# Serving the experts in rising order of their load, with a buffer for every tile of selected rows

## The chip, the cores and the metric

The kernel runs on one core of a Trainium2 chip. The core has five engines that run their own instruction queues: TensorE (PE, matrix products into PSUM; PEld is its weight load), VectorE (DVE), ScalarE (ACT), GpSimd (POOL) and SyncE (SP, which here only issues DMA transfers). The metric is the time of one execution on the device, in microseconds (us).

## The reference, cut to what matters

```python
def _attn_ref(q, k, v, f):           # 2 x 8 heads, 576 tokens, 64 wide
    scores = scale * np.matmul(q, k.transpose(0, 1, 3, 2))
    decay = cum[:, :, :, None] - cum[:, :, None, :]    # cumsum of log f
    scores = np.where(causal, -1000000000.0, scores + decay)
    ...
    return np.matmul(attn, v)

def _moe_ref(x, w_gate, w1, w2, capacity):   # 1152 tokens x 512, 8 experts, capacity 288
    expert_idx = np.argmax(x @ w_gate, axis=1)
    for i in range(N):
        e = expert_idx[i]
        if counts[e] < capacity:
            disp[e, counts[e]] = x[i]
            pos[i] = counts[e]; counts[e] += 1; keep[i] = True
    h = np.maximum(np.einsum('ecd,edf->ecf', disp, w1), 0.0)    # 512 -> 1024
    y = np.einsum('ecf,efd->ecd', h, w2)                         # 1024 -> 512
    out[i] = gate_w[i] * y[expert_idx[i], pos[i]]                # where keep[i]

def _moe2_ref(x, w_in, w_out):       # dense: 512 -> 2048 -> 512
    h = x @ w_in
    g = np.where(pos, h, np.where(neg, 0.0, (h + beta) ** 2 / (4.0 * beta)))
    return g @ w_out
```

The three parts follow each other: attention, eight experts to which every token is routed by its largest logit, and a dense layer on the result.

## The kernel before

Each engine has its program written out by hand; semaphores join them. Nothing is scheduled at run time except the order of the experts, which the kernel works out from the data.

**Precision.** An operand of a product is held as a high part and a low part (what the high part leaves over), both in a reduced float32 form (fp32r). A product of x and a weight is made of three: hi·hi, lo·hi and hi·lo, summed in PSUM. So every piece of weights or activations is "cut": ScalarE writes the high part (`cut_hi` L285, `cut_x_hi` L957), VectorE the low part by a subtraction (`cut_lo` L294, `cut_x_lo` L1314).

**Routing.** After attention the tokens lie in ten tiles of up to 128 rows (`TILES`). VectorE computes the gate, the one-hot choice and, with ten small products on TensorE (L697 to L703), the running count of every expert. The first expert's tokens take a short way: `sel[:, i]` (L1205, `compare`) is a 0/1 matrix of 128 rows x 288 places for tile i, `sx[:, i]` holds the tile's scaled rows as a high part (ScalarE, `select_hi` L928) and a low part (VectorE, `select_lo` L1261), and TensorE multiplies the two (`select`, L706 to L717), four products of 288 columns for a part of a tile, so 80 in all. The sum is expert 0's x, transposed, which ScalarE and VectorE cut into `xe` (L949, L1291). `sx` has `SXR` = 6 buffers, so `select_hi(6)` and later ones wait for TensorE (`sx_used`); TensorE takes the low part of tile i only after the high part of tile i + `SLAG` (4). VectorE makes four `sel` tiles, then works out where each token goes in the sorted order (L1230 to L1255, "the placing chain"), then alternates `select_lo` and the other six `compare`.

All other tokens go through DRAM: ScalarE scales the rows (`scaled_rows` L934) between its `select_hi`, GpSimd scatters each of the ten tiles to `x_scratch` in sorted order (L466), SyncE loads nine tiles of sorted rows (`x_sorted`, L399), and TensorE transposes them into `x_t` in the second half of expert 0 (`sorted_t` L726, at places given by `SORT_AT`). After its low parts VectorE computes the order of the experts and their first rows (L1277 to L1288, "the order chain").

**Turns.** Expert 0 is turn 0. Experts 1 to 7 take turns 1 to 7 sorted by their kept counts; `key`, `tie` and `ahead` (L1232, L449, L1235) make the rank. A turn's width is fixed when the program is built: the largest of seven counts may be 288, the r-th largest at most N // r:

```python
WIDTH = [CAP] + [min(CAP, N // r) for r in range(1, E)]   # 288 288 288 288 288 230 192 164
WIDE = 6
```

A turn has a first half (512 to 1024: eight tiles `m` of four steps) and a second half (1024 to 512: 32 steps), so 64 products. A turn of at most `WIDTH[WIDE]` = 192 columns takes hi times the high and the low part of x as one matmul of twice the width, and lo times the high part as another (`expert_product` L737); the two halves of the wide result lie side by side in PSUM and ScalarE (`h_add` L990, `y_add` L978) and VectorE (L1306, L1332) add them. Wider turns take three matmuls into one place.

**What paces the weights.** Each expert's weights come in four loads of 1 MB ("chunks" 4e to 4e+3: two of w1, two of w2) through three stage buffers (`load_chunk` L248; SyncE issues them in order, each after the chunk three before it has been cut). In turn e the second pair is cut during the first half (`W2_CUTS`), the first pair of the next turn at the end of the turn, after `cut_x_hi` and `cut_x_lo` for the next turn. TensorE begins a turn after `xe_lo` and the cut of that turn's second chunk (L785, L786). In tile m = 3 of a turn, VectorE and ScalarE also write out the result of the turn before (`y_high` L969, `y_low` L1324), which the second half waits for (L765).

Of the kernel before, what the change touches and what calls it, by code (L numbers as in the profile page):

```python
# [23 lines left out]
P = 128  # L24
# [11 lines left out]
N = BATCH * S  # L36
DM = HEADS * D
E, FF = 8, 1024
CAP = N // E * 2
WIDTH = [CAP] + [min(CAP, N // r) for r in range(1, E)]  # L40
WIDE = 6
FD = 2048
# [13 lines left out]
ST = N // P  # L56
SXR, SLAG = 6, 4
XW = DM + 4
# [13 lines left out]
def program(nc, q, k, v, f, w_gate, w1, w2, w_in, w_out, out):  # L72
    ctx = ExitStack()
    with ctx:
# [61 lines left out]
        small = sb("small", [P, 16, TILES * E], F32, route)  # L136
        sx = sb("sx", [P, SXR, 2, DM], F32R, route)
        sel = sb("sel", [P, TILES, CAP], F32R, route)
# [11 lines left out]
        hid = sb("hid", [P, KF, 2, CAP], F32R, exp)  # L150
        h_add = sb("h_add", [P, 2, WIDTH[WIDE]], F32, exp)
        y_add = sb("y_add", [P, KD, WIDTH[WIDE]], F32, exp)
        exp.close()
# [39 lines left out]
        gates, places0 = sem("gates"), sem("places0")  # L193
        sel_sb, sx_hi, sx_lo, sx_used = sem("sel_sb"), sem("sx_hi"), sem("sx_lo"), sem("sx_used")
        x0_ps, x0_hi, x0_lo = sem("x0_ps"), sem("x0_hi"), sem("x0_lo")
# [217 lines left out]
        def _(pool):  # L413
# [34 lines left out]
            step(g.tensor_copy(tie[:], erank_i[:]))  # L448
            step(g.memset(tie[:, 0:1], 1.0e6))  # L449
            step(g.memset(erank[64:128, LAST, :], 0.0))  # L450
# [71 lines left out]
        def _(pe):  # L522
# [175 lines left out]
            for d in range(1, TILES):  # L698
                mm(before[:, d * E:], ones_b[:], onehot[:, 0:TILES - d, :].rearrange("p t e -> p (t e)"),
                   start=False, stop=(d == TILES - 1))  # L700
            for t in range(TILES):
# [4 lines left out]
            def select(i, part):  # L706

                pe.wait_ge(sx_hi if part == 0 else sx_lo, i + 1)
                if part == 0:
                    pe.wait_ge(sel_sb, i + 1)  # L710
                for kk in range(KD):
                    last = mm(bank(4 + kk, CAP), sx[:, i % SXR, part, P * kk:P * kk + P], sel[:, i],
                              start=(i == 0 and part == 0), stop=(i == TILES - 1 and part == 1))
                    if i == TILES - 1 and part == 1:
                        last.then_inc(x0_ps, 1)
                if part == 1 and i < TILES - 1:
                    last.then_inc(sx_used, 1)  # L717

            pe.wait_ge(xl_sb, BH)
            for i in range(TILES + SLAG):  # L720
                if i < TILES:
                    select(i, 0)
                if i >= SLAG:
                    select(i - SLAG, 1)

# [11 lines left out]
            def expert_product(b, w, hi, lo, x, first, last):  # L737

                if w <= WIDTH[WIDE]:
                    if last:  # L740
                        mm(bank(b, w), lo, x[:, 0, 0:w], start=False, stop=False)
                    done = mm(bank(b, 2 * w).rearrange("p (r s) -> p r s", r=2), hi, x[:, :, 0:w], start=first, stop=last)
                    return done if last else mm(bank(b, w), lo, x[:, 0, 0:w], start=False, stop=False)
                mm(bank(b, w), hi, x[:, 0, 0:w], start=first, stop=False)  # L744
                mm(bank(b, w), lo, x[:, 0, 0:w], start=False, stop=False)  # L745
                return mm(bank(b, w), hi, x[:, 1, 0:w], start=False, stop=last)  # L746
# [100 lines left out]
        def _(act):  # L847
# [77 lines left out]

            ROWS_AT = {5: [0, 1], 6: [2, 3], 7: [4], 8: [5], 9: [6, 7, 8, 9]}

            def select_hi(i):  # L928
                if i >= SXR:
                    act.wait_ge(sx_used, i - SXR + 1)  # L930
                A.activation(sx[:, i % SXR, 0].rearrange("p (h d) -> p h d", h=HEADS), rows(i), ACT.Copy,
                             scale=small[:, 5, i:i + 1]).then_inc(sx_hi, 1)
# [9 lines left out]
            for i in range(TILES):  # L942
                select_hi(i)
                for r in ROWS_AT.get(i, []):
                    scaled_rows(r)
            act.wait_ge(xr_a, TILES)
# [22 lines left out]
            def y_high(e, m):  # L969

                if e == 0:
                    act.wait_ge(pads, 3)
                else:
                    act.wait_ge(y_lo, e)
                act.wait_ge(y_ps, KD * e + m.stop)
                w = WIDTH[e]
                if e >= WIDE:
                    A.activation(y_add[:, m, 0:w], y_banks[:, m, w:2 * w], ACT.Copy).then_inc(y_part, 1)  # L978
                A.activation(y_t[:, 0, m, window(off[e], e)], y_banks[:, m, 0:w], ACT.Copy).then_inc(y_hi, 1)

            for e in range(E):
                for m in range(KF):
# [3 lines left out]
                    w = WIDTH[e]  # L986
                    if e >= WIDE:
                        if KF * e + m >= KF * WIDE + 2:
                            act.wait_ge(h_lo, KF * e + m - 1)
# [55 lines left out]
        def _(dve):  # L1045
# [181 lines left out]
            dve.wait_ge(places0, 2)  # L1227
            for i in range(4):
                compare(i)
            then(V.tensor_scalar(count, bank(1, E), float(CAP), None, ALU.min))  # L1230
            V.tensor_scalar(capped, before, float(CAP), None, ALU.min).then_inc(r_side, 1)
            then(V.scalar_tensor_tensor(out=key, in0=count, scalar=float(E), in1=tie[:], op0=ALU.mult, op1=ALU.add))  # L1232
            dve.wait_ge(r_side, 1)
            V.reduce_sum(kept_before, by_tile(capped), AX_X).then_inc(r_side, 1)
            then(V.tensor_tensor(ahead, along(key), across(key), ALU.is_gt))  # L1235
            V.scalar_tensor_tensor(out=by_tile(is_kept), in0=by_tile(before), scalar=float(CAP), in1=onehot[:],
# [24 lines left out]
            def select_lo(i):  # L1261
                dve.wait_ge(sx_hi, i + 1)
                V.scalar_tensor_tensor(out=sx[:, i % SXR, 1].rearrange("p (h d) -> p h d", h=HEADS), in0=rows(i),
                                       scalar=small[:, 5, i:i + 1],
                                       in1=sx[:, i % SXR, 0].bitcast(F32).rearrange("p (h d) -> p h d", h=HEADS),
                                       op0=ALU.mult, op1=ALU.subtract).then_inc(sx_lo, 1)

            for i in range(TILES):
                select_lo(i)
                if i + 4 < TILES:  # L1270
                    compare(i + 4)

# [26 lines left out]
            def hidden_lo(i):  # L1299
                m = i % KF  # L1300
                w, sums = WIDTH[i // KF], bank(m % 4, WIDTH[i // KF])
                if i // KF >= WIDE:
                    sums = h_add[:, m % 2, 0:w]
                    dve.wait_ge(h_part, i - KF * WIDE + 1)
                    dve.wait_ge(h_hi, i + 1)
                    V.tensor_tensor(sums, bank(m % 4, w), sums, ALU.add).then_inc(h_sum, 1)  # L1306
                    dve.wait_ge(h_sum, i - KF * WIDE + 1)
                dve.wait_ge(h_hi, i + 1)
# [16 lines left out]
            def y_low(e, m, done):  # L1325
                at, y = window(x_off[e], e), y_banks[:, m, 0:WIDTH[e]]
                if e >= WIDE:
                    y = y_add[:, m, 0:WIDTH[e]]
# [101 lines left out]
```

## Time and profile before

| | before |
|---|---|
| median of 3 runs | 544.44 us (544.41 to 544.74) |
| the profiled execution | 544.83 us, of which the span of its instructions is 543.0 us |
| attention, to the last normalized tile | 0 to about 124 us |
| routing, to expert 0's first product | about 124 to 144.29 us |
| expert 0 with the sorting | 144.29 to 173.81 us |
| turns 1 to 7 | 173.81 to 334.79 us |
| dense layer and output | 334.79 to 543.0 us |

The stages are cut where TensorE starts the first instruction of the next one. The 1.83 us around the span are start and end of the execution.

### The profile page before, as it was taken

To read this page: it belongs to the slowest core of one execution; us is meant where nothing else is said; L and a number is where in the kernel's file an instruction comes from. 1 tells how busy PE (TensorE), PEld (TensorE's weight loads), DVE (VectorE), ACT (ScalarE), POOL (GpSimd) and SP (SyncE) were. 2 spreads that over 40 slices of the span, in tenths; PEclk is the share of its full clock that TensorE was granted. 3 is DMA by queue.
4 is the path that set the end of the run, shared out by engine and by line. 5 is a ranking of instruction groups with operands and counts; after the bars stand their busy time and mean duration, and the time that the engine had idled before them with its cause. 6 is when DMAs were issued, how large, how long until landed. Compare 5 with 4: busy or idle time off the path is not lost. (4 is left out here: it accounts for less than half of the span.)

```text
span 543.0 us, 9084 instructions
## 1 busy us (share of the span) xinstructions
PE 526.6 (97%) x3426; PEld 458.9 (85%) x3426; DVE 315.0 (58%) x649; ACT 284.1 (52%) x573; POOL 36.0 (7%) x53
## 2 busy tenths in 40 slices
PE   8999999997999999999999999999999999999995
PEld 3566666665899999999999998899999999999993
DVE  4556666769564747484846988866444334344441
ACT  4677777754654637373644956755433343334340
POOL 5000000001812000000000000000002000020002
PEclk9899999998999999999999999999999999999998
DMA  5996474100686262644547382453001000010001
GB/s 117 249 281 166 115 209 145 24 1 19 205 285 231 79 233 92 218 153 158 179 159 277 98 276 100 122 149 117 1 0 43 17 2 0 1 58 1 1 0 59
DMA packets 51099, 63.00 MB, mean 116 GB/s; under 512 B 30512, under 2 KB 30544, under 8 KB 51056
## 3 DMA queue, kind: packets, MB, share of 16 engines
q1 hardware_dynamic: 48448, 57.38, 33.7%
q0 software_dynamic: 1520, 4.75, 2.4%
q8 instruction: 27, 0.44, 0.3%
q10 hardware_dynamic: 1088, 0.30, 0.3%
q14 instruction: 16, 0.13, 0.1%
HBM read 57.65 MB, written 4.77 MB: 115 GB/s over the span
## 5 line engine op out<-in xcount | busy, mean ns | idle before, releaser
L299 DVE TENSOR_TENSOR slot<-stage,slot 128x1024 fp32r<-128x1024 f32 x80 | 95.9, 1222 | 17.3 <-ACT slot L292 17.2
L1030 ACT ACTIVATE act_t<-ps,half 128x384 f32<-128x384 f32 x48 | 27.9, 581 | 110.7 <-PE ps L806 110.7
L292 ACT ACTIVATE slot<-stage 128x1024 fp32r<-128x1024 f32 x80 | 82.0, 1053 | 2.8 <-DMA stage<-in_moe_w_out_dram 1.8
L1388 DVE SCALAR_TENSOR_TENSOR act_t<-act_t 128x384 f32<-128x384 f32 x48 | 26.8, 559 | 91.0 <-ACT act_t L1030 91.0
L804 PE MATMUL ps<-y_t,slot 128*128 128x384 f32 x192 | 65.2, 340 | 1.0 <-DVE y_t L1335 1.0
L806 PE MATMUL ps<-y_t,slot 128*128 128x384 f32 x192 | 64.6, 336 | 0.0
L805 PE MATMUL ps<-y_t,slot 128*128 128x384 f32 x192 | 64.4, 336 | 0.0
L991 ACT ACTIVATE hid<-ps 128x288 fp32r<-128x288 f32 (+3 forms) x64 | 24.7, 386 | 64.8 <-PE ps L746 64.1
L815 PE MATMUL ps<-slot,g_t 128*128 128x512 f32 x144 | 56.7, 394 | 0.7 <-DVE g_t L1381 0.7
L744 PE MATMUL ps<-xe,slot 128*128 128x288 f32 (+1 forms) x192 | 55.8, 291 | 0.7 <-DVE xe L1291 0.7
L816 PE MATMUL ps<-slot,g_t 128*128 128x512 f32 x144 | 56.5, 393 | 0.0
L744 PE MATMUL ps<-hid,slot 128*128 128x288 f32 (+1 forms) x192 | 56.2, 293 | 0.0
L817 PE MATMUL ps<-slot,g_t 128*128 128x512 f32 x144 | 56.0, 389 | 0.0
L745 PE MATMUL ps<-hid,slot 128*128 128x288 f32 (+1 forms) x192 | 56.0, 292 | 0.0
L745 PE MATMUL ps<-xe,slot 128*128 128x288 f32 (+1 forms) x192 | 56.0, 292 | 0.0
L746 PE MATMUL ps<-hid,slot 128*128 128x288 f32 (+1 forms) x192 | 55.9, 291 | 0.0
L746 PE MATMUL ps<-xe,slot 128*128 128x288 f32 (+1 forms) x192 | 55.9, 291 | 0.0
L1093 DVE CUSTOM_DVE_ANT_0 sc<-ps,cb 128x128 f32<-128x128 f32 (+4 forms) x72 | 34.9, 518 | 31.2 <-PE ps L554 18.9
L1309 DVE SCALAR_TENSOR_TENSOR hid<-ps,hid 128x288 fp32r<-128x288 f32 (+1 forms) x48 | 21.2, 444 | 40.3 <-ACT hid L991 40.0
L885 ACT ACTIVATE sc<-sc,nmax 128x128 f32<-128x128 f32 (+4 forms) x72 | 41.5, 577 | 1.9 <-DVE nmax L1093 1.9
L804 PEld LDWEIGHTS ps<-y_t,slot 128*128 128x128 f32 x192 | 36.1, 188 | 3.7 <-DVE slot L299 1.2
L805 PEld LDWEIGHTS ps<-y_t,slot 128*128 128x128 f32 x192 | 36.0, 188 | 1.7
(193 smaller groups left out, 1048.1 us busy)
## 6 DMA issues: line engine op xcount, KB each, us to landing
stage<-in_moe_w_dram SPq DMA_DIRECT2D x32, 1024.0 KB, 5.3
cb<-c_scratch SPq DMA_DIRECT2D x7, 576.0 KB, 4.1
stage<-in_moe_w_in_dram SPq DMA_DIRECT2D x6, 512.0 KB, 3.8
stage<-in_moe_w_out_dram SPq DMA_DIRECT2D x6, 512.0 KB, 3.7
x_sorted<-x_scratch SPq DMA_DIRECT2D x9, 258.0 KB, 5.4
q_nat<-in_q_dram SPq DMA_DIRECT2D x16, 128.0 KB, 2.7
v_nat<-in_v_dram SPq DMA_DIRECT2D x16, 128.0 KB, 2.5
cb<-c_scratch SPq DMA_DIRECT2D x14, 144.0 KB, 4.1
```

Of the source, the lines that this page charges most:

```text
L292: nc.scalar.activation(s[:, 0, at], stages[n_buf][:, at], ACT.Copy).then_inc(w_hi, 1)
L299: nc.vector.tensor_tensor(s[:, 1, at], stages[stage_of(g)[0]][:, at], s[:, 0, at].bitcast(F32), ALU.subtract).then_inc(w_lo, 1)
L744: mm(bank(b, w), hi, x[:, 0, 0:w], start=first, stop=False)
L745: mm(bank(b, w), lo, x[:, 0, 0:w], start=False, stop=False)
L746: return mm(bank(b, w), hi, x[:, 1, 0:w], start=False, stop=last)
L804: mm(bank(j % 2, TC), hi, y_t[:, 0, kk, TC * c:TC * c + TC], start=(kk == 0), stop=False)
L805: mm(bank(j % 2, TC), hi, y_t[:, 1, kk, TC * c:TC * c + TC], start=False, stop=False)
L806: last = mm(bank(j % 2, TC), lo, y_t[:, 0, kk, TC * c:TC * c + TC], start=False, stop=(kk == KD - 1))
L815: mm(b, gh, hi, start=(j == 0), stop=False)
L816: mm(b, gh, lo, start=False, stop=False)
L817: return mm(b, gl, hi, start=False, stop=(j == NJ - 1))
L885: A.activation(s, s, ACT.Exp, scale=-1.0, bias=nmax[:, n % 4, hd:hd + 1], accum_out=rowsum[:, p % 2, hd, t:t + 1]).then_inc(exped, 1)
```

## The change

The order of the experts is reversed: `tie` and the comparison of keys are turned round, so that turn 1 is the least loaded of experts 1 to 7 and turn 7 the most loaded. The widths follow: 288, 164, 192, 230, 288, 288, 288, 288. Turns 1, 2 and 3 (`TWICE`) take the doubled form; the turn of 230 columns, which had three matmuls for a product, is new among them (2 x 230 = 460 columns in one matmul). `sx` has ten buffers, `sx_used` is gone, and the three engines do their parts of the routing in straight order: TensorE all high parts and then all low parts; ScalarE all `select_hi` and then all `scaled_rows`; VectorE all ten `compare`, then the placing chain, then all ten `select_lo`. TensorE also gives the running counts free before it makes the totals (`r_ps` counts to 2).

```diff
-WIDTH = [CAP] + [min(CAP, N // r) for r in range(1, E)]
-WIDE = 6
+WIDTH = [CAP] + [min(CAP, N // r) for r in range(E - 1, 0, -1)]
+TWICE = (1, 2, 3)
-SXR, SLAG = 6, 4
-        sx = sb("sx", [P, SXR, 2, DM], F32R, route)
+        sx = sb("sx", [P, TILES, 2, DM], F32R, route)
-            step(g.memset(tie[:, 0:1], 1.0e6))
+            step(g.memset(tie[:, 0:1], -1.0e6))
@@ TensorE
-                mm(before[:, d * E:], ones_b[:], onehot[:, 0:TILES - d, :].rearrange("p t e -> p (t e)"),
-                   start=False, stop=(d == TILES - 1))
+                last = mm(before[:, d * E:], ones_b[:], onehot[:, 0:TILES - d, :].rearrange("p t e -> p (t e)"),
+                          start=False, stop=(d == TILES - 1))
+            last.then_inc(r_ps, 1)
-                if part == 1 and i < TILES - 1:
-                    last.then_inc(sx_used, 1)
-            for i in range(TILES + SLAG):
-                if i < TILES:
-                    select(i, 0)
-                if i >= SLAG:
-                    select(i - SLAG, 1)
+            for part in range(2):
+                for i in range(TILES):
+                    select(i, part)
-                if w <= WIDTH[WIDE]:
+                if w <= WIDTH[TWICE[-1]]:
@@ ScalarE
-            ROWS_AT = {5: [0, 1], 6: [2, 3], 7: [4], 8: [5], 9: [6, 7, 8, 9]}
-                if i >= SXR:
-                    act.wait_ge(sx_used, i - SXR + 1)
-                for r in ROWS_AT.get(i, []):
-                    scaled_rows(r)
+            for i in range(TILES):
+                scaled_rows(i)
-                if e >= WIDE:
+                if e in TWICE:
@@ VectorE
-            for i in range(4):
+            for i in range(TILES):
                 compare(i)
+            dve.wait_ge(r_ps, 2)
-            then(V.tensor_tensor(ahead, along(key), across(key), ALU.is_gt))
+            then(V.tensor_tensor(ahead, along(key), across(key), ALU.is_lt))
             for i in range(TILES):
                 select_lo(i)
-                if i + 4 < TILES:
-                    compare(i + 4)
-                if i // KF >= WIDE: ...
+                if i // KF in TWICE: ...
```

On VectorE, in the routing part before the change, the ten low parts (`sx`) stand after the placing chain (its last row is the rank, `small` of 64 columns), mixed with six `sel`:

```order
L1254 TENSOR_TENSOR dest<-small 128x10
L1255 TENSOR_REDUCE small<-small 128x8
L1263 SCALAR_TENSOR_TENSOR sx<-xl,small,sx 128x512
L1205 TENSOR_SCALAR sel<-slot_f,small 128x288
L1263 SCALAR_TENSOR_TENSOR sx<-xl,small,sx 128x512
L1205 TENSOR_SCALAR sel<-slot_f,small 128x288
...
L1205 TENSOR_SCALAR sel<-slot_f,small 128x288
L1263 SCALAR_TENSOR_TENSOR sx<-xl,small,sx 128x512 x4
L1277 TENSOR_TENSOR small<-small,slot_f 128x64
```

After the change the same place on VectorE reads as below; the row of ten `sel` stands ahead of the placing chain, of which the first and the last two rows are shown:

```order
L1197 TENSOR_SCALAR sel<-slot_f,small 128x288 x10
L1223 TENSOR_SCALAR small<-ps 128x8
...
L1247 TENSOR_TENSOR dest<-small 128x10
L1248 TENSOR_REDUCE small<-small 128x8
L1256 SCALAR_TENSOR_TENSOR sx<-xl,small,sx 128x512 x10
L1268 TENSOR_TENSOR small<-small,slot_f 128x64
```

Six `sel` moved ahead of the placing chain, and the ten low parts follow it with nothing between them.

On ScalarE, before, the scaled rows (`xr`) are put between the last four high parts (`sx`):

```order
L931 ACTIVATE sx<-xl,small 128x512 x6
L938 ACTIVATE xr<-xl,small 128x512 x2
L931 ACTIVATE sx<-xl,small 128x512
L938 ACTIVATE xr<-xl,small 128x512 x2
L931 ACTIVATE sx<-xl,small 128x512
L938 ACTIVATE xr<-xl,small 128x512
...
L938 ACTIVATE xr<-xl,small 128x512 x4
L949 ACTIVATE xe<-ps 128x288 x4
```

After, on ScalarE, from the first high part to expert 0's `xe` and the first hidden tiles:

```order
L923 ACTIVATE sx<-xl,small 128x512 x10
L930 ACTIVATE xr<-xl,small 128x512 x10
L941 ACTIVATE xe<-ps 128x288 x4
L983 ACTIVATE hid<-ps 128x288 x3
```

All high parts moved ahead of all scaled rows.

On VectorE in turn 1, which is 164 columns wide after the change (`h_add` is the sum of the halves, `hid` the low part, `slot` a cut of weights, `y_t` the result of turn 0):

```order
L1297 TENSOR_TENSOR h_add<-ps,h_add 128x164
L1300 SCALAR_TENSOR_TENSOR hid<-h_add,hid 128x164
L298 TENSOR_TENSOR slot<-stage,slot 128x1024
L1297 TENSOR_TENSOR h_add<-ps,h_add 128x164
L1300 SCALAR_TENSOR_TENSOR hid<-h_add,hid 128x164
L1297 TENSOR_TENSOR h_add<-ps,h_add 128x164
L1300 SCALAR_TENSOR_TENSOR hid<-h_add,hid 128x164
L298 TENSOR_TENSOR slot<-stage,slot 128x1024
L1297 TENSOR_TENSOR h_add<-ps,h_add 128x164
L1300 SCALAR_TENSOR_TENSOR hid<-h_add,hid 128x164
L1326 TENSOR_TENSOR y_t<-ps,y_t 128x4x288
```

These rows stood in turn 7 before, where a summed write-out of 768 columns (`y_add`, then `y_t`) took the place of the plain one of 4 x 288.

## Rows read from the trace of the kernel before

**Rows 1.** the page, part 1: busy us (share of the span) xinstructions.

```profile
PE 526.6 (97%) x3426; PEld 458.9 (85%) x3426; DVE 315.0 (58%) x649; ACT 284.1 (52%) x573; POOL 36.0 (7%) x53
```

**Rows 2.** whom TensorE waited for: total us, times, longest.

```profile
PE ps L712 <- DVE sel L1205: 2.4, 1, 2.4
PE ps L804 <- DVE y_t L1335: 1.0, 1, 1.0
```

**Rows 3.** timeline of TensorE, routing: start us, us, instruction, [idle before].

```profile
132.73 10.82 PE L712 MATMUL ps<-sel,sx 128*128 128x288 f32 x64 [2.44 <-DVE sel L1205]
144.29 0.37 PE L744 MATMUL ps<-xe,slot 128*128 128x288 f32 x1 [0.75 <-DVE xe L1291]
```

**Rows 4.** one stretch: us, busy of PE PEld DVE ACT POOL, granted clock, DMA.

```profile
132.65:136.06 3.41, 3.33 (x14) 3.36 (x15) 3.41 (x7) 1.40 (x3) 2.48 (x2) 0.50 0.20 77
```

**Rows 5.** timeline of TensorE: turns 5, 6, 7, dense part, first instructions.

```profile
275.36 0.27 PE L744 MATMUL ps<-xe,slot 128*128 128x230 f32 x1
...
296.79 0.35 PE L742 MATMUL ps<-xe,slot 128*128 128x384 f32 x1
...
315.43 0.39 PE L742 MATMUL ps<-xe,slot 128*128 128x328 f32 x1
...
334.79 0.41 PE L804 MATMUL ps<-y_t,slot 128*128 128x384 f32 x1 [1.03 <-DVE y_t L1335]
```

**Rows 6.** timeline of VectorE in turns 6 and 7.

```profile
298.81 0.36 DVE L1306 TENSOR_TENSOR h_add<-ps,h_add 128x192 f32<-128x192 f32 x1 [4.55 <-ACT hid L991]
...
310.70 4.63 DVE L299 TENSOR_TENSOR slot<-stage,slot 128x1024 fp32r<-128x1024 f32 x4
317.36 0.33 DVE L1306 TENSOR_TENSOR h_add<-ps,h_add 128x164 f32<-128x164 f32 x1 [2.04 <-ACT hid L991]
...
322.40 0.95 DVE L1332 TENSOR_TENSOR y_add<-ps,y_add 128x768 f32<-128x768 f32 x1
323.51 0.96 DVE L1335 TENSOR_TENSOR y_t<-y_add,y_t 128x768 f32 x1 [0.16 <-DVE y_add L1332]
...
327.93 5.97 DVE L299 TENSOR_TENSOR slot<-stage,slot 128x1024 fp32r<-128x1024 f32 x5
```

**Rows 7.** timeline of VectorE in the routing stretch.

```profile
126.94 1.21 DVE L1205 TENSOR_SCALAR sel<-slot_f,small 128x288 fp32r<-128x288 f32 x4
...
131.56 0.74 DVE L1263 SCALAR_TENSOR_TENSOR sx<-xl,small,sx 128x512 fp32r<-128x512 f32 x1
132.22 0.36 DVE L1205 TENSOR_SCALAR sel<-slot_f,small 128x288 fp32r<-128x288 f32 x1
...
140.09 0.75 DVE L1263 SCALAR_TENSOR_TENSOR sx<-xl,small,sx 128x512 fp32r<-128x512 f32 x1 [0.48 <-ACT sx L931]
...
143.69 1.19 DVE L1291 TENSOR_TENSOR xe<-ps,xe 128x288 fp32r<-128x288 f32 x3 [1.64 <-ACT xe L949]
```

**Rows 8.** timeline of ScalarE in the routing stretch.

```profile
126.88 3.79 ACT L931 ACTIVATE sx<-xl,small 128x512 fp32r<-128x512 f32 x6 [1.44 <-DVE small L1202]
...
135.03 0.72 ACT L931 ACTIVATE sx<-xl,small 128x512 fp32r<-128x512 f32 x1 [2.01 <-PE ps L712]
```

**Rows 9.** timeline of GpSimd: scatters of scaled rows.

```profile
133.27 1.18 POOL L466 DMA_INDIRECT x_scratch<-xr,dest  x1 [117.96 <-ACT xr L938]
...
138.25 1.30 POOL L466 DMA_INDIRECT x_scratch<-xr,dest  x1 [0.30 <-ACT xr L938]
...
146.21 0.90 POOL L466 DMA_INDIRECT x_scratch<-xr,dest  x1 [0.30 <-issue]
```

**Rows 10.** timeline of SyncE: loads of sorted rows and expert weights.

```profile
151.31 5.43 SPq L399 DMA_DIRECT2D x_sorted<-x_scratch  x9
156.92 13.19 SPq L255 DMA_DIRECT2D stage<-in_moe_w_dram  x4
```

**Rows 11.** timeline of TensorE: the first transposes of sorted rows.

```profile
158.68 1.03 PE L734 MATMUL ps<-ident,x_sorted 128*128 128x128 f32 x8
```

**Rows 12.** loads of sorted rows (line 399), from issue to landing.

```profile
DMA to landing us min/median/max: 2.8/5.4/6.2
```

## What the change was predicted to do

> **What bounds the kernel now.** The page comes first: TensorE is busy for 97% of the span, no other engine above 58% [rows 1]. So only two kinds of saving count: a gap of TensorE closed, or TensorE's own work made shorter. The waits name the gaps: the largest single one is 2.4 us, the selection of expert 0's rows waiting for VectorE; the next, 1.0 us, lies at the start of the dense part [rows 2]. Then the timeline, stage by stage.
>
> Routing: after the 2.44 us gap 64 selection matmuls take 10.82 us, and expert 0 starts at 144.29 after another 0.75 us [rows 3]. The gap has a second price: in the stretch that begins at its end the granted clock is 0.50, the lower of the two levels (1.2 GHz), for 3.41 us, and 14 matmuls run in it [rows 4]. So this stage is held first by VectorE, then by TensorE itself.
>
> Turns: turn 5 (230 columns) takes 296.79 - 275.36 = 21.43 us, turn 6 (192) 18.64, turn 7 (164) 19.36 with the 1.03 us wait behind it [rows 5]. The narrower turn 7 is not the shorter one. VectorE shows why: in turn 6 its first work comes 2.02 us after TensorE's start (it needs a finished tile), and its last of four cuts ends at 310.70 + 4.63 = 315.33, 0.10 us before turn 7 starts. In turn 7 it starts 1.93 us late and cuts until 333.90 [rows 5, 6]. Doubled turns therefore go at VectorE's pace: start lag plus its work.
>
> **Routing, part by part.** VectorE: an interval between `sel` tiles is (1.21 - 0.37) / 3 = 0.28 us, and a low part holds it for 132.22 - 131.56 = 0.66 us [rows 7]. Six `sel` more stand ahead of the placing chain: 6 x 0.28 = 1.68 us. The first low part moves from 131.56 to 133.24, ten follow each other at 0.66, and the order chain starts at 139.84; before it started 0.66 after 140.09, at 140.75. That is 0.91 us earlier; what goes are pauses: from 131.56 to 140.75 VectorE took 9.19 us for what at these intervals is 10 x 0.66 + 6 x 0.28 = 8.28, the marked 0.48 us wait for ScalarE among them. The order chain took until 143.69 - 1.64 = 142.05, so 1.30 us, and ends now at 141.14. Before, VectorE then idled 1.64 us because TensorE was late; now TensorE has the low parts to come at 0.66 us a tile while outside the slow stretch 50 matmuls took 10.82 - 3.41 = 7.41 [rows 3, 4], at most 0.59 for a tile's four, so it keeps up.
>
> TensorE's 2.44 us gap is filled by the high parts of tiles 4 to 9. ScalarE makes them at (3.79 - 0.72) / 5 = 0.61 us each from 126.88, without the 2.01 us wait for a free buffer [rows 8]: the tenth is there at about 133.1, TensorE ends it near 133.7, and the first low part is complete at 133.24 + 0.74 = 133.98. No gap of more than half a microsecond is left, so I count the full clock. The last low part is complete at about 139.95; four matmuls (0.4 us to the first result) and ScalarE's copy (under 0.7) reach 141.0, just inside 141.14. TensorE's first product came 144.29 - 143.69 = 0.60 us after VectorE's first `xe`: 141.74. **Gain 2.55 us.** `r_ps` in two steps gives nothing of its own; VectorE has no idle time marked ahead of its first `sel` [rows 7].
>
> The cover for this: the scattered rows must not come late. The placing chain ends 1.68 us later, `scaled_rows` start at about 133.35, and the first scatter goes out some 1.65 us later than 133.27. A scatter takes 1.30 + 0.30 = 1.60 us while VectorE is dense, 0.90 + 0.30 at the end, (146.21 - 133.27) / 9 = 1.44 on average before, early waits for ScalarE in it [rows 9]; I take 1.4. The last one then leaves at about 147.5, 1.3 later. The sorted rows can be loaded at 151.31 now, 5.1 us after the last scatter [rows 10]; a weight load, released by the order chain and so 0.9 us earlier, shares the DMA engines with the scatters. So the loads are between not late and 1.3 us late. TensorE asks for the first sorted tiles at 158.68, in the new time 156.1 [rows 11]. A load takes 2.8 to 6.2 us [rows 12]; if the first are the quick ones, tiles 0 and 1 are there by 155.5, up to 1.3 later at worst 156.8. I take **0.1 us** of stall, bounds 0 and 0.7. Behind these loads in SyncE's queue stands the second chunk of turn 1, issued at 156.92. The last of the four loads of that row waits for its cut and is issued near 169.7, so the cut was done 4.1 us before turn 1 began at 173.81; 2.5 us earlier and 1.3 us later still fit.
>
> **The turns.** Turn 1 (164), at turn 7's rates on VectorE: lag 1.93; first work to the end of the fourth cut 327.93 + 1.17 - 317.36 = 11.74; without the summed write-out (322.40 to 324.47, 2.07), with a plain one of 1152 columns (0.96 x 1152 / 768 = 1.4); then `cut_x_lo` of 768 columns 0.95 and four cuts 4.63 [rows 6]: 18.6 us. Turn 2 (192): turn 6's 315.33 - 296.79 = 18.54, plus a summed write-out of 656 columns (1.77) for a plain one of 920 (1.15), plus 264 columns more in `cut_x_lo` (0.33 at 1.25 ns a column): 19.5. Turn 3 (230): 19.5, plus 16 instructions of 38 columns more (0.76), plus 0.3 and 0.3 for the wider write-out and `cut_x_lo`: 20.85. Together 58.95 us.
>
> TensorE alone in turn 3: three matmuls of 230 take 21.43 / 64 = 0.335 us; the pair 384 + 192 takes at most 18.64 / 64 = 0.29, and 460 + 230 lies between that (114 columns for nothing) and 0.29 x 690 / 576 = 0.35 (each at full price; no gain). I take the middle, 0.32, so 20.5 us: TensorE could save 0.9, but VectorE's 20.85 leaves 0.6, and with 0.35 the turn would last 22.3.
>
> The Trainium skill, "TensorE: Matmul & The Clock Gate", section "Back-to-back issue gap", gives a matmul its columns at 2.4 GHz and 2.5 ns on top; by that three matmuls of 230 would take 0.295 us and the pair 0.2925. That is an estimate of 0.16 us saved in the turn, and the sum by it would be 0.4 us smaller. The trace does not agree with it for 230 columns: each of the three takes 0.112 us [rows 5].
>
> Turns 4 to 7 are 288 wide in three matmuls as turns 1 to 4 were; they last (275.36 - 173.81) / 4 = 25.4 us, against some 18 us of VectorE's work, turn 3's summed write-out included. Turn 7 so ends with VectorE idle: it writes out while TensorE works, and the 1.03 us wait of the dense part (1.2 with the matmul's own time) goes. Before, turns 5 to 7 with that wait took 334.79 - 275.36 = 59.43. **Gain 0.5 us.** Bounds: 4.0 us more if TensorE set the pace in all three (18.64 x 164 / 192 = 15.9 at least, 18.5, 20.5); 1.0 lost if turn 3 lasts 22.3.
>
> **Sum.** 2.55 - 0.1 + 0.5 = 2.95. From the profiled execution, 544.83 us, that gives 541.9; the median of the runs is 0.39 lower, so **541.5 us**, its own range 540.6 to 542.5.
>
> **Rivals.** (1) The scatters run late: ten at 1.60 us from 134.9 leave the last at 149.3, 3.1 us later, and the loads with it. TensorE then stalls about 2.3 us in the sorting: 543.8. For it: 1.60 with a dense VectorE [rows 9], and VectorE is denser now. Against: the last issues took 1.20. The Trainium skill, "SBUF — State Buffer", section "SBUF: two separate sides", describes this as descriptors of GpSimd's DMA held up while VectorE holds the shared port; the longer issues agree with it, no run here separates them.
> (2) TensorE's clock falls again, because low parts at VectorE's pace leave it idle a fifth of the time, and it is idle 1.2 us before expert 0. At the lower level 14 matmuls ran in 3.41 us [rows 4], and at twice the clock half that time does; such a stretch inside expert 0 costs 1.7 us: 543.2. Against: the fall before came after 2.44 us without any matmul.
> (3) Slower: weights starve the narrow turns. They now follow at once on the sorting, where loads were slow, and each needs four chunks in 18.6 to 20.9 us. The second chunk of the next turn is issued after the second cut of turn 1 (lag 1.9, three tiles at 0.63, two cuts at 1.16: 6.1 us in) and is wanted by ScalarE about 15 in. Beyond 8.9 us of landing each microsecond is paid once a turn; from 9.9 us in three turns the gain is gone, and at 10.6 the time is 544.44 - 2.95 + 3 x 1.7 = 546.6. Against: turn 6 had the same loads, and its four last cuts follow without a pause [rows 6]; no load of sorted rows took over 6.2 us [rows 12].
> (4) The turns go at TensorE's pace or near it, because VectorE hides its lag: up to 4.0 more, 537.5 to 540.6.
>
> **Chances.** Forecast 0.62, (1) 0.13, (2) 0.06, (3) 0.06, (4) 0.08, a change without any effect on the end 0.05. A measurement of this kernel tells about 0.2%, 1.1 us, from no change. Faster by more: forecast, (4), most of (2) and a third of (1): 0.80. Within: most of (1), the last case: 0.13. Slower: (3): 0.07. The range 539.8 to 543.9 takes in the forecast, (1), (2) and part of (4).
>
> **What would show it.** Right: expert 0 starts 2.3 to 2.7 us earlier; no gap of TensorE above 0.5 us in the selection and a clock of 1.00 throughout; ten `sel` at 0.28 and ten low parts at 0.66; turns 1 to 3 last 18.6, 19.5 and 20.9 us, each ended by a cut of VectorE; no wait ahead of the dense part. Wrong: a wait of a transpose for a load of sorted rows (1), a stretch of 0.50 clock after 127 us (2), a cut that waits for a load in turns 1 to 3 (3).

## The result, and the profile after

The changed kernel takes 541.43 us (median of 4 runs, 541.03 to 541.76), the kernel before 544.42 beside it: a ratio of 0.9942 [0.9926, 0.9958]. Measured a second time it was 0.994 [0.9924, 0.9956]. The forecast was 541.5. The profiled span falls from 543.0 to 539.8 us.

The page of the kernel after, part 1, answers to [rows 1]; under it the longest waits of TensorE, which answer to [rows 2].

```profile
PE 526.2 (97%) x3362; PEld 456.3 (85%) x3362; DVE 317.4 (59%) x655; ACT 286.1 (53%) x579; POOL 35.1 (6%) x53
```

```profile
PE ps L738 <- issue: 1.6, 2, 0.9
PE ps L527 <- DVE ones_b L1039: 1.1, 1, 1.1
```

Both waits of [rows 2] are gone, the 2.4 us in the selection and the 1.0 us at the dense part. What heads the list now, 1.6 us in two pieces at L738, are the starts of turns 2 and 3.

The timeline of TensorE after, in the routing stretch and where each turn and the dense part start; it answers to [rows 3, 5, 11].

```profile
128.28 13.05 PE L712 MATMUL ps<-sel,sx 128*128 128x288 f32 x80
142.07 0.37 PE L740 MATMUL ps<-xe,slot 128*128 128x288 f32 x1 [0.75 <-DVE xe L1282]
...
156.46 1.03 PE L730 MATMUL ps<-ident,x_sorted 128*128 128x128 f32 x8
...
171.59 0.31 PE L738 MATMUL ps<-xe,slot 128*128 128x328 f32 x1
...
190.02 0.42 PE L738 MATMUL ps<-xe,slot 128*128 128x384 f32 x1 [0.91 <-issue]
...
209.74 0.45 PE L738 MATMUL ps<-xe,slot 128*128 128x460 f32 x1 [0.69 <-issue]
...
230.69 0.37 PE L740 MATMUL ps<-xe,slot 128*128 128x288 f32 x1
...
332.32 0.33 PE L800 MATMUL ps<-y_t,slot 128*128 128x384 f32 x1
332.49 0.34 PE L801 MATMUL ps<-y_t,slot 128*128 128x384 f32 x1
332.66 0.34 PE L802 MATMUL ps<-y_t,slot 128*128 128x384 f32 x1
332.84 0.34 PE L800 MATMUL ps<-y_t,slot 128*128 128x384 f32 x1
```

The 80 selection matmuls are one row without a marked pause, and the dense part starts without a wait. VectorE, ScalarE and GpSimd after, in the routing stretch, answer to [rows 7 to 9]:

```profile
127.49 2.88 DVE L1197 TENSOR_SCALAR sel<-slot_f,small 128x288 fp32r<-128x288 f32 x10
...
133.76 6.71 DVE L1256 SCALAR_TENSOR_TENSOR sx<-xl,small,sx 128x512 fp32r<-128x512 f32 x10
140.39 0.21 DVE L1268 TENSOR_TENSOR small<-small,slot_f 128x64 f32<-128x64 f32 x1
...
141.29 0.17 DVE L1279 CAST starts<-small 128x8 int32<-128x8 f32 x1
141.47 1.55 DVE L1282 TENSOR_TENSOR xe<-ps,xe 128x288 fp32r<-128x288 f32 x4
```

```profile
127.45 6.25 ACT L923 ACTIVATE sx<-xl,small 128x512 fp32r<-128x512 f32 x10 [1.45 <-DVE small L1194]
```

```profile
135.50 1.27 POOL L465 DMA_INDIRECT x_scratch<-xr,dest  x1 [120.22 <-ACT xr L930]
137.07 1.00 POOL L465 DMA_INDIRECT x_scratch<-xr,dest  x1 [0.30 <-ACT xr L930]
...
147.28 0.90 POOL L465 DMA_INDIRECT x_scratch<-xr,dest  x1 [0.30 <-issue]
```

The stretch of the low parts (the 1.00 is the granted clock) answers to [rows 4], SyncE's loads to [rows 10], and VectorE at the ends of turns 1 and 3 to [rows 6]:

```profile
133.70:141.00 7.30, 7.30 (x45) 6.12 (x45) 7.26 (x16) 6.25 (x11) 4.29 (x5) 1.00 0.29 111
```

```profile
152.06 4.18 SPq L398 DMA_DIRECT2D x_sorted<-x_scratch  x9
```

```profile
185.30 4.62 DVE L298 TENSOR_TENSOR slot<-stage,slot 128x1024 fp32r<-128x1024 f32 x4
192.11 0.36 DVE L1297 TENSOR_TENSOR h_add<-ps,h_add 128x192 f32<-128x192 f32 x1 [2.19 <-ACT hid L983]
...
225.97 4.62 DVE L298 TENSOR_TENSOR slot<-stage,slot 128x1024 fp32r<-128x1024 f32 x4
```

To compare executions I cut each trace into stages: routing is from the first `sel` to expert 0's first product (before 144.29 - 126.94 = 17.35 us [rows 3, 7], after 142.07 - 127.49 = 14.58), turn r from its first product to the next turn's. Where the code is the same these agree within about 0.05 us between traces, the routing before aside (run 2). Whole times do not: the first `sel` came between 126.8 and 130.5 us in the traces of this study, whatever the kernel. In most of them a stretch of 0.50 clock, 3.4 or 6.8 us long, falls at different places of the first 45 us. That stretch is not all of it: runs 4 and 9 have none, and their first `sel` came at 128.01 and 126.77; in attention TensorE once waits 3.1 us for VectorE (`nmax`) in run 4 and 1.9 us in run 9.

The span's 3.17 us, in these stages: routing 17.35 - 14.58 = +2.77. Turns 1 to 3 last 18.43, 19.72 and 20.95 us, together 59.10, against 59.43 for turns 5 to 7 with the dense part's wait [rows 5], +0.33, of which turn 4 gives 0.08 back (25.47 for 25.39). From the dense part's first product to the first one with its second weights (L815 before, L811 after): 7.01 before, 6.31 after, +0.70. The first `sel` came 127.49 - 126.94 = 0.55 later. The one edit ahead of it, `r_ps`, is not the reason: VectorE's step from `onehot` to the first `sel` takes 1.21 us before and 1.19 after. In this execution the stretch of lower clock early in the span lasted 6.83 us and not 3.41, which may be the reason; no run shows it.

The +0.70 was in no step of the forecast. In the kernel before the next three groups of TensorE behind the start at 334.79 came at:

```profile
335.46 0.44 PE L804 MATMUL ps<-y_t,slot 128*128 128x384 f32 x1
...
336.21 0.44 PE L804 MATMUL ps<-y_t,slot 128*128 128x384 f32 x1
...
336.96 0.44 PE L804 MATMUL ps<-y_t,slot 128*128 128x384 f32 x1
```

The first tile waits for turn 7's summed write-out piece by piece (`y_lo`), and VectorE makes the four pieces one every 0.75 us:

```profile
334.31 0.33 DVE L1335 TENSOR_TENSOR y_t<-y_add,y_t 128x164 f32 x1 [0.16 <-DVE y_add L1332]
...
335.07 0.33 DVE L1335 TENSOR_TENSOR y_t<-y_add,y_t 128x164 f32 x1 [0.20 <-DVE y_add L1332]
...
335.83 0.33 DVE L1335 TENSOR_TENSOR y_t<-y_add,y_t 128x164 f32 x1 [0.18 <-DVE y_add L1332]
...
336.57 0.33 DVE L1335 TENSOR_TENSOR y_t<-y_add,y_t 128x164 f32 x1 [0.18 <-DVE y_add L1332]
```

TensorE's groups start 0.4 to 0.5 us behind the start of each piece. Unhindered a group takes 332.84 - 332.32 = 0.52, as after. The view of waits names only the first.

### The profile page after: what moved, and what is told of

It reads as the page before. It is cut to its first block and busy times, and to the rows that moved or that the text cites. A ratio compares the mean times of both kernels' runs of the same rounds, so it can differ in the third digit from the quotient of the medians.

```text
span 539.8 us, 8987 instructions
## 1 busy us (share of the span) xinstructions
PE 526.2 (97%) x3362; PEld 456.3 (85%) x3362; DVE 317.4 (59%) x655; ACT 286.1 (53%) x579; POOL 35.1 (6%) x53
## 5 line engine op out<-in xcount | busy, mean ns | idle before, releaser
L811 PE MATMUL ps<-slot,g_t 128*128 128x512 f32 x144 | 56.7, 394 | 0.7 <-DVE g_t L1372 0.7
L740 PE MATMUL ps<-xe,slot 128*128 128x288 f32 x160 | 47.2, 295 | 0.8 <-DVE xe L1282 0.7
L740 PE MATMUL ps<-hid,slot 128*128 128x288 f32 x160 | 47.4, 296 | 0.0
L741 PE MATMUL ps<-hid,slot 128*128 128x288 f32 x160 | 47.2, 295 | 0.0
L741 PE MATMUL ps<-xe,slot 128*128 128x288 f32 x160 | 47.2, 295 | 0.0
L742 PE MATMUL ps<-hid,slot 128*128 128x288 f32 x160 | 47.1, 294 | 0.0
L742 PE MATMUL ps<-xe,slot 128*128 128x288 f32 x160 | 47.1, 294 | 0.0
L1300 DVE SCALAR_TENSOR_TENSOR hid<-ps,hid 128x288 fp32r<-128x288 f32 x40 | 18.1, 454 | 31.7 <-ACT hid L983 31.7
```

The source lines that it names most:

```text
L811: mm(b, gh, hi, start=(j == 0), stop=False)
```

## Experiments

All ran in five rounds beside the kernel before, whose median there was 544.76 us (runs 1 to 4), 544.9 (5 to 8) and 544.84 (9 to 12). "Routing" and "turns" are the stages above, "dense start" is the stage that fell from 7.01 to 6.31, and line numbers are those of each run's own kernel.

**1 and 2. The halves of the change.** Run 1 has the routing alone (ten `sx` buffers, all ten `compare` first, all high parts first, `scaled_rows` behind `select_hi`, `r_ps` in two steps), in the falling order; run 2 the rest (`WIDTH`, `TWICE`, `tie`, `is_lt`) on the old routing.

> The kernel before with the routing of the changed one (ten buffers, all high parts first, ten sel tiles first), experts in falling order as before. Theory: the routing is worth about 2.8 us by itself (expert 0 starts 2.2 us earlier in the changed kernel's profile although its attention ended 0.55 us later), so 541.6 us, 541.2 to 542.1, and the ratio to before 0.9949. Rival A (the turns brought the gain, the time won in routing is lost again in the sorting, because the scatters leave later): 543.5 or more. Rival B (the routing brought all of it and the turns cost something): 541.2 or less.

Measured: 542.71 us, 0.9954 [0.9937, 0.9971]; routing 14.59 us, turns as before, dense start 7.02. The time lies above the expected 541.2 to 542.1, the ratio beside the expected 0.9949.

> The changed kernel with the routing of before: rising order and the doubled turn of 230 columns alone. Theory: turns 1 to 7 gain 0.25 us and the start of the dense part 0.7 us more, because turn 7 leaves VectorE idle: 543.4 us, 543.1 to 543.9. Rival A (the turns brought most): 542.4 or less. Rival B (VectorE's pace at the early narrow turns eats it all): 544.2 or more.

Measured: 544.07 us, 0.9991 [0.9977, 1.0005], in total not told from no change, and above the expected 543.1 to 543.9. In the stages the gain is there: turns 18.43, 19.70, 20.93, dense start 6.32. Routing took 16.36 us with the old code, 0.99 less than before, although TensorE's gap was still there. Its selection on TensorE, and the stretch that begins in the gap:

```profile
133.21 3.43 PE L712 MATMUL ps<-sel,sx 128*128 128x288 f32 x24 [2.42 <-DVE sel L1205]
137.16 5.90 PE L712 MATMUL ps<-sel,sx 128*128 128x288 f32 x40 [0.52 <-ACT sx L931]
```

```profile
132.00:135.41 3.41, 2.20 (x17) 2.23 (x17) 3.41 (x8) 2.21 (x4) 1.34 (x2) 1.00 0.00 0
```

The granted clock stays 1.00 here: the same gap does not always cost the clock.

**3. Turn 3 back to three matmuls**, the 230-column part of the change undone.

```diff
-TWICE = (1, 2, 3)
+TWICE = (1, 2)
```

> The changed kernel, but the turn of 230 columns takes three matmuls for a product again. Theory: turn 3 lasts 21.4 us at TensorE's pace instead of 20.95, so 0.4 to 0.5 us more: 541.9. Rival (460 columns cost what they would one by one, the doubled form gains nothing, or the sums on VectorE cost what TensorE saves): 541.4 or less.

Measured: 542.16 us, 0.9948 [0.993, 0.9966]; turn 3 21.51 us against 20.95. Turn 4 is 0.08 shorter here (25.39), so from turn 1 to the dense part the two-product form of 230 columns is worth 161.20 - 160.73 = 0.47 us. Without it turns 1 to 3 take 59.65 us, 0.22 more than the 59.43 before: the rising order by itself loses in the turns, and gains at the dense start alone.

**4. No additions for the hidden layer.** VectorE takes the low part from the first PSUM half alone, so 24 additions are gone.

```diff
-                    V.tensor_tensor(sums, bank(m % 4, w), sums, ALU.add).then_inc(h_sum, 1)
-                    dve.wait_ge(h_sum, i - KF * TWICE[0] + 1)
+                    sums = bank(m % 4, w)
```

> The changed kernel without VectorE's 24 additions of the two halves of a hidden tile in turns 1 to 3: the low part of the hidden values is cut from the first half alone, so the low part of x times the weights is left out of it. Theory (VectorE sets the pace of the doubled turns): turns 1, 2, 3 fall to TensorE's 17.0, 18.4 and about 20.4 us, together 3.3 us less than 59.1: 538.1 us, 537.7 to 538.8. Rival A (TensorE or the loads of weights set it): 541 or more. Rival B (460 + 230 columns cost more than 0.32 us a product): turn 3 stays at 20.9 and the time is 538.6.

Measured: 539.19 us, 0.9912 [0.988, 0.9944]. Its turns 1 to 3, by stretch (us, then busy of PE, PEld, DVE, ACT, POOL; granted clock; DMA):

```profile
172.11:189.02 16.91, 16.91 (x130) 16.91 (x129) 13.60 (x18) 12.92 (x26) 0.00 (x0) 1.00 0.47 161
189.02:207.48 18.46, 18.46 (x129) 18.46 (x129) 14.28 (x19) 13.52 (x27) 0.00 (x0) 1.00 0.69 233
207.48:228.16 20.68, 20.68 (x130) 19.23 (x129) 15.19 (x19) 14.43 (x27) 0.00 (x0) 1.00 0.65 224
```

By the profile, in which the ends of matmuls are modelled, TensorE is now busy throughout, so I take these as its own times: 56.05 us against 59.10. The median lies above the expected 537.7 to 538.8, the turns came as expected. VectorE's work holds turn 1 by 1.52, turn 2 by 1.26, turn 3 by only 0.27 us. 20.68 / 64 gives 0.323 us for 460 + 230.

**5. Ten buffers alone**, in the kernel before.

```diff
-SXR, SLAG = 6, 4
+SXR, SLAG = 10, 4
```

> The kernel before with ten buffers for the selected rows and nothing else: ScalarE never waits for TensorE. Theory (the 2.4 us gap is ended by VectorE's fifth sel tile, not by the buffers, and after it TensorE at the lower clock is the bound): 544.2 us, 543.8 to 544.5, the gap still 2.4 us and a granted clock of 0.5 behind it. Rival (ScalarE's 2.0 us wait for a buffer was the bound): 543.0 or less.

Measured: 544.72 us, 1.0002 [0.9982, 1.0022]; routing 16.55 us, 0.80 less than before, where 0.2 was expected. The gap and the lower clock behind it (from 132.96 for 3.41 us) stay; the 64 matmuls after it take 10.02 us for 10.82 [rows 3], since ScalarE no longer waits for a buffer:

```profile
133.49 10.02 PE L712 MATMUL ps<-sel,sx 128*128 128x288 f32 x64 [2.42 <-DVE sel L1205]
```

In the whole time 0.8 us does not stand out of this spread.

**6. TensorE kept busy in the gap**, nine idle products ahead of the fifth tile.

```diff
+                if i == 4:
+                    spin(9, 3)
```

> The kernel before with nine idle products of 512 columns (about 1.9 us) put ahead of the fifth tile's high part, where TensorE waited 2.4 us; nothing else moves. Theory (the gap's second price is the lower clock behind it): the granted clock stays at 1.00 and the selection gains about 1.4 us: 543.0 us, 542.5 to 543.6. Rival (VectorE's row of low parts and sel tiles paces the selection anyhow): 544.1 or more, at whatever clock.

Measured: 544.64 us, 0.9987 [0.9968, 1.0006]; no lower clock in the selection, routing 16.38 us. That is run 2's 16.36, where the clock did not fall by itself. So the fall costs 17.35 - 16.36 = about 1.0 us, and not all of the 1.7 that the slow stretch takes on TensorE alone; 1.4 was expected. The median is not told from no change and lies where the rival had it, so this rests on the stage.

**7. All ten `compare` first**, with six buffers and the old order on TensorE.

```diff
-            for i in range(4):
+            for i in range(TILES):
                 compare(i)
...
-                if i + 4 < TILES:
-                    compare(i + 4)
```

> The kernel before with all ten sel tiles ahead of the placing chain and nothing else; six buffers and TensorE's mixed order stay. Theory (the parts need each other: without all the high parts first TensorE only waits for the first low part instead of the fifth sel, now 1.7 us later): a gap of 2.5 to 3.2 us, the lower clock behind it, the time within 0.7 us of before: 544.4, 543.8 to 545.1. Rival (the place of the sel tiles is what brings the gain): 542.5 or less.

Measured: 545.84 us, 1.0014 [0.9993, 1.0035], above the expected 543.8 to 545.1 and not told from no change; routing 17.79 us, the gap 3.13.

```profile
134.31 9.96 PE L712 MATMUL ps<-sel,sx 128*128 128x288 f32 x60 [3.13 <-DVE sx L1263]
```

TensorE wants tile 0's low part after the fifth high part, and VectorE makes that 1.68 us later.

**8. The start of a turn split.** In the changed kernel TensorE waits at a turn's start for both chunks of w1, though its first products read only the first.

```diff
+                        if m == 0 and kk >= 2:
+                            wait_cut(pe, 4 * e + 1, kk - 2)
...
-                wait_cut(pe, 4 * e + 1)
+                wait_cut(pe, 4 * e)
```

> The changed kernel, but TensorE begins a turn when the first chunk of its weights is cut and waits for the two halves of the second chunk only in the third and fourth step of its first tile. Theory (VectorE's last cuts end the doubled turns, and VectorE then idles 1.9 us until a tile is finished): in turns 2, 3 and 4 TensorE starts some 1.2 us before VectorE ends, and VectorE's first work comes about 0.5 us earlier, each time: 1.0 to 1.6 us less, 540.1 us. Rival (the turn is paced by something behind the first tile, a load or ScalarE): 541.2 or more.

Measured: 540.14 us, 0.9914 [0.9882, 0.9945]; turns 17.36, 19.06 and 20.69, the stage from turn 1's first product to the dense part 158.70 us against 160.73. The expectations of runs 9 to 11 name this stage from expert 0's first product; their figures are for the one from turn 1.

**9 and 10. The changed kernel and the split start side by side**, without further edits.

> The changed kernel once more, as the yardstick of the kernel beside it with the split wait. Theory: 0.9942 of the kernel before, some 541.4 us; the stage from expert 0's first product to the dense stage 160.7 us, turns 1 to 3 at 18.43, 19.72 and 20.95. Rival (its gain of 3 us was a matter of the clock early in attention): the ratio comes out above 0.997.

Measured: 541.52 us, 0.994 [0.9924, 0.9956]; the stage 160.72 us.

> The changed kernel with TensorE's wait at a turn's start split over the chunks: the first products of the next expert wait for its first cut only. Theory: the stage from expert 0's first product to the dense stage is 158.7 us again, 2.0 less than in the changed kernel beside it, and the whole is 2.0 us shorter than that, about 539.4 us, 0.9905 of the kernel before. Rival (the first measurement's 1.3 us in the median is what it is worth, the rest being given back in the dense stage): 540.1 us or more, and the dense stage longer by 0.7.

Measured: 540.07 us, 0.9911 [0.9893, 0.9928]; the stage 158.69 us, the dense part as long as before (6.32 and 201.18 us). The stage is 2.0 us shorter in both traces, the medians 1.3 (run 8 against the first measurement) and 1.5, which is nearer the rival's number than the expected 2.0. The rival's reason, a longer dense part, is not there; the first `sel`, 129.45 here and 126.77 in run 9, shows how the start of a run blurs the medians. In this kernel turn 1 ends, and VectorE's last cuts lie, as follows:

```profile
190.94 0.34 PE L738 MATMUL ps<-xe,slot 128*128 128x384 f32 x1
```

```profile
187.27 4.63 DVE L298 TENSOR_TENSOR slot<-stage,slot 128x1024 fp32r<-128x1024 f32 x4
193.20 0.36 DVE L1299 TENSOR_TENSOR h_add<-ps,h_add 128x192 f32<-128x192 f32 x1 [1.30 <-ACT hid L985]
```

The cuts run until 191.90, and turn 2 starts 0.96 us ahead of that; VectorE's pause before its first work falls from 2.19 to 1.30 us. This version is faster than the kernel before. Against the changed kernel the stage and two pairs of medians say the same, though the intervals of runs 9 and 10 still touch (0.9924 and 0.9928).

**11. The split start in the falling order**, on run 1's kernel with the edit of run 8.

> The new routing on the kernel before, in the falling order of experts with no third-term sums outside TensorE, and the split wait. Theory: in the falling order the narrow turns stand last, where TensorE alone waits at the start of turn 7 and of the dense stage; the split wait gives some 0.5 us at turn 7 and nothing at the dense stage, whose start stays near 7.0 us: from expert 0's first product to the dense stage 160.4 us against 160.95, total about 542.2, 0.9954 of the kernel before less 0.001. Rival (the split wait alone carries most of the gain of the fastest version, and the rising order with its products in one adds nothing): 540 to 540.7 us, 0.992.

Measured: 541.99 us, 0.9946 [0.9931, 0.9962]; turns 5 to 7 21.44, 18.43 and 19.28, dense start 7.02, and its 1.03 us wait still there; the stage 160.69. The time is near the expected 542.2, and the rival's 540 to 540.7 is out. Turn 6 gains 0.2 us (0.5 was expected): 18.43 is TensorE's own time for 192 columns (18.46 in run 4), so no more was to be had there. Turn 7 gains 0.06, since its end is the dense part's wait. The split pays with the rising order, 2.0 us, and hardly here, 0.26.

**12. Ten buffers and all high parts first**, VectorE's order as before.

```diff
-            for i in range(TILES + SLAG):
-                if i < TILES:
-                    select(i, 0)
-                if i >= SLAG:
-                    select(i - SLAG, 1)
+            for part in range(2):
+                for i in range(TILES):
+                    select(i, part)
```

> The kernel before with ten buffers and all ten high parts ahead of the ten low parts, where VectorE still makes a selection and its low part in the old helper's way and ScalarE its cast. Theory (the gap of TensorE closes only when the placing chain no longer waits behind VectorE's low parts): the ten selections run on end, since no low part stands between them and no buffer is awaited, so the gap of 2.4 us shrinks to below 1 us, and from the first selection to expert 0 it is 14.6 to 15.2 us against 17.35; total 541.9 to 542.5 us. Rival (the ten buffers alone carry the routing's gain, the order of the parts adds nothing): 16.5 us as with ten buffers alone, the gap of 2.4 us stays, total 543.6 or more.

Measured: 545.86 us, 1.0017 [1.0007, 1.0027]; routing 17.86 us, so slightly slower than before. The expectation was wrong in its first step: VectorE's order is the old one, so six selections still alternate with low parts behind the placing chain, and do not run on end. Its TensorE:

```profile
135.92 0.76 PE L712 MATMUL ps<-sel,sx 128*128 128x288 f32 x4 [2.42 <-DVE sel L1203]
136.86 0.81 PE L712 MATMUL ps<-sel,sx 128*128 128x288 f32 x4 [0.18 <-ACT sx L929]
137.90 9.36 PE L712 MATMUL ps<-sel,sx 128*128 128x288 f32 x56 [0.23 <-DVE sel L1203]
```

The gap stays, and all 40 low-part matmuls now stand behind the last selection, so TensorE ends late: its last product is read by ScalarE only in time for an `xe` at 147.40, while VectorE's order chain was done at 144.30.

## Why the prediction was right, step by step

**Routing: predicted 2.55, measured 2.77.** The shape came as worked out: ten `sel` at 0.28, ten low parts at 0.66, TensorE without a pause. From the first `sel` to the order chain it is 12.90 us, predicted 139.84 - 126.94 = 12.90. The order chain took 1.08 instead of 1.30, which is the 0.22 of difference: its last cast took 0.39 us in the trace that the prediction was read from and 0.17 after. In the thirteen other traces, of either routing, the chain takes 1.07 to 1.08, so 1.30 was a single reading; its cause is open. From `xe` to the product 0.60, as predicted. In the span expert 0 starts 144.29 - 142.07 = 2.22 us earlier, just short of the sign's 2.3 to 2.7, since the first `sel` came 0.55 later.

What the step did not say is which part does it. The parts alone: ten buffers 0.80 us gained, `compare` first 0.44 lost, high parts first with ten buffers 0.51 lost; all together 2.77 gained. Moving VectorE's selections forward pays only if TensorE has them to work on, and for that it needs its own order and a buffer for each tile. Its second price, the clock, was paid in [rows 4] and in runs 5, 7 and 12, but not in run 2. So of the 2.77 about 1.0 is the clock and 1.8 the order of the work and the buffers; in an execution of the kernel before whose clock did not fall, the gain is 1.8 alone.

**The sort: predicted 0.1, measured 0.** The last scatter leaves 147.28 - 127.49 = 19.79 us after the first `sel` (predicted 147.5 - 126.94 = 20.56, before 19.27), and the first transposes follow expert 0's start by 156.46 - 142.07 = 14.39 us, as before [rows 3, 11]; turn 0 lasts 29.52 us in both. Rival 1 wanted a scatter every 1.60 us; they came every (147.28 - 135.50) / 9 = 1.31, where 1.4 was predicted.

**Turns 1 to 3: predicted 18.6, 19.5, 20.85; measured 18.43, 19.72, 20.95**, in sum 59.10 against 58.95. In turns 1 and 2 the predicted pace holds: VectorE's lag (from the turn's start to its first addition) is 1.86 and 2.09 us, its last cut ends 0.10 us before the next turn starts (185.30 + 4.62 = 189.92, then 190.02), and run 4 shows that without its additions they are shorter. In turn 3 VectorE's last cut ends at 230.59, 20.85 us in, as predicted, and again 0.10 us before the next turn starts; but TensorE would need 20.68 by itself (predicted 20.5), so VectorE holds this turn by 0.27 us only, and the cause is nearly on both. The price of 460 + 230, taken in the middle of 0.29 to 0.35 as 0.32, is at most 0.323. By the formula that the Trainium skill, "TensorE: Matmul & The Clock Gate", section "Back-to-back issue gap", gives for an isolated matmul, the pair would take an estimated 0.2925 us. Run 4's turn 3, at 0.323 in a row of pairs, does not agree; the prediction had used the formula for such a row.

**The dense start: predicted 1.2, gone in whole, and 0.70 more.** This is the term that was mis-sized. The forecast counted the one wait that the trace names and not the three groups of TensorE behind it that ran at VectorE's 0.75 us.

**The rivals.** The clock did not fall in expert 0 (2); no cut waited for a load in the narrow turns (3); TensorE's own pace in them (4) is real, 3.05 us away by run 4, but the kernel does not reach it. Part of the reason is that TensorE waits for all four last cuts at a turn's start: run 8 takes 2.0 us by waiting for the first two.

The median came out 0.07 us from the forecast, and that close it is luck, since the steps were off by more: by the stages the gain is 2.77 + 0.25 + 0.70 = 3.72 us, by the medians 2.99, and 3.32 the second time. That the kernel before pays the lower clock in some executions only (1.0 us, run 2) and the spread of attention's end (up to 3.7 us) may both blur it; how much each takes is open.

## What to carry to other kernels

When a gap has several causes in a row (a buffer, the order of the producer, the order of the consumer), undoing one alone can lose time (two of the three here did), so try them together before dropping the idea. Put the stage in which a second engine sets the pace where a slack stage follows it, and let the consumer wait for the piece that it reads first and not for the whole. Compare stages of traces where effects of a microsecond are at stake and the runs' spread is as large.

## What was not expected of the hardware

- The granted clock after a 2.4 us gap of TensorE was 0.50 for 3.41 us in four executions ([rows 4], runs 5, 7 and 12, with a gap of 3.13 in run 7) and 1.00 in one (run 2). In run 12 the stretch began at 137.45, 1.53 us behind the gap's end; in the other three it began 0.08 to 0.53 us ahead of it.
- GpSimd's scatters were not slower beside a denser VectorE. Between 133.70 and 141.00 of the changed kernel VectorE is busy for 7.26 of 7.30 us; the first scatter took 1.27 us, those issued from 137.07 on 0.90 to 1.00; before, four of the first five took 1.18 to 1.33 [rows 9]. The Trainium skill, "SBUF — State Buffer", section "SBUF: two separate sides", says that GpSimd cannot write its DMA's descriptors while VectorE runs an instruction in a two-port mode. No run here shows whether that made the long issues, or which instruction did: in runs 2, 5, 6 and 12 the third scatter, beside two `compare`, took 0.97 us, and the fourth, beside low parts alone, 1.30 or 1.31. In run 2:

```profile
136.88 0.97 POOL L466 DMA_INDIRECT x_scratch<-xr,dest  x1 [0.30 <-issue]
138.15 1.31 POOL L466 DMA_INDIRECT x_scratch<-xr,dest  x1 [0.31 <-issue]
```

- The last cast of the order chain took 0.39 us in the trace of the kernel before and 0.17 in all others. That VectorE stood idle behind it is not the reason: it did so in runs 2, 5, 6, 7 and 12 too, for 1.6 to 3.1 us. The cast in the trace of the kernel before, and in run 2 with the idle time behind it:

```profile
141.66 0.39 DVE L1288 CAST starts<-small 128x8 int32<-128x8 f32 x1
```

```profile
141.42 0.17 DVE L1288 CAST starts<-small 128x8 int32<-128x8 f32 x1
143.20 1.55 DVE L1291 TENSOR_TENSOR xe<-ps,xe 128x288 fp32r<-128x288 f32 x4 [1.61 <-ACT xe L949]
```
